# Attention then two MLPs, fp32 on one core: phi's positive part, the last keys' product and the row factors placed differently

## What was changed

- The positive part of phi, relu(q), is no longer written by ScalarE and then summed; instead GpSimd adds q to relu(-q), which is the same, one pass of 128 x 640 (phi_line), and ScalarE's exponential of the pair waits for it.
- The last 64 keys fill half a tile. Their probabilities are now copied into the other half (copy_end, GpSimd), the values' last 64 rows are doubled on the host, and VectorE subtracts only in partitions 64 to 127. One product of the stacked hi and lo parts stands for the two.
- The row factors R are turned right before the last phi tile, in the same bank, 128 columns on; both stand ahead of times_v(2). Four phi tiles and the last one are copied and split as one operation of 576 columns, after R's copy. R's place goes from the ring, which has ten places.
- The loads of the next pair are issued ahead of the row factors' round trip through DRAM.

```diff
-RING = (G, Q0, C00, C01, C10, R, C11, C2, C3, PHI, TAIL)
+RING = (G, Q0, C00, C01, C10, C11, C2, C3, PHI, TAIL)
-LAST_BANKS = {C00: 5, C01: 0, C10: 1, C11: 2, C2: 3, C3: 4, R: 3, PHI: 5, TAIL: 2}
-LAST_BEFORE = {C00: G, C3: Q0, R: C2, PHI: C00, TAIL: C11, Q0: C3}
+LAST_BANKS = {C00: 4, C01: 0, C10: 1, C11: 2, C2: 3, C3: 5, PHI: 4, TAIL: 5}
+LAST_BEFORE = {C00: G, C3: Q0, PHI: C00, TAIL: C3, Q0: TAIL}
...
@@ sync @@
             for g in range(3, PAIRS + 4):
+                if is_pair(g - 1):
+                    load_qk(g - 1)
+                    load_nat(g - 1)
                 if is_pair(g - 4):
                     spread_r(g - 4)
                 if g in (10, 12, 14):
                     load_weights(STAGES + (g - 10) // 2)
-                if is_pair(g - 1):
-                    load_qk(g - 1)
-                    load_nat(g - 1)
...
@@ gpsimd @@
+            def copy_end(p):
+                u = p % 2
+                pool.wait_ge(exp_done[LAST], p + 1)
+                pool.tensor_copy(prob[:, u, P_ALL - REST:P_ALL], prob[:, u, P_ALL - 2 * REST:P_ALL - REST]).then_inc(end_twice, 1)
...
+            def phi_line(p):
+                u = p % 2
+                pool.wait_ge(q_negated, p + 1)
+                if p >= 2:
+                    pool.wait_ge(turned[TAIL], p - 1)
+                q = nat[:, u, QT * P:2 * QT * P].rearrange("p (t c) -> p t c", t=QT)
+                pool.tensor_tensor(phi[:, u], q, phi_exp[:, :, :], ALU.add).then_inc(phi_line_done, 1)
...
                 if is_pair(g - 2):
                     phi_by_z(g - 2)
+                if is_pair(g - 1) and g >= 2:
+                    phi_line(g - 1)
                 if is_pair(g - 1):
                     round_vm(g - 1)
                 if is_pair(g - 2):
                     low_vm(g - 2)
+                    copy_end(g - 2)
                     factors(g - 2)
...
@@ tensor @@
-                elif before == R and q >= 0:
-                    pe.wait_ge(rounded[R], q + 1)
+                elif before in (PHI, TAIL) and q >= 0:
+                    pe.wait_ge(low_done[TAIL], q + 1)
...
                     if c == C3:
+                        pe.wait_ge(end_twice, p + 1)
...
-                elif c == R:
-                    pe.wait_ge(r_ready, p + 1)
-                    mm = pe.transpose(ps[0:2 * FULL + 1, at:at + P], r_nat[:, u, 0:2 * FULL + 1], ident[:, :])
...
                 else:
+                    pe.wait_ge(r_ready, p + 1)
+                    pe.transpose(ps[0:2 * FULL + 1, at + P:at + 2 * P], r_nat[:, u, 0:2 * FULL + 1], ident[:, :])
                     mm = pe.transpose(ps[:, at:at + P], phi[:, u, LAST, :], ident[:, :])
...
-                    for part, pt in enumerate((pt_hi, pt_lo)):
+                    for part, pt in enumerate((pt_hi, pt_lo)[0:1 if t == LAST else 2]):
...
                     first_values(g - 2, 0)
-                    turn(g - 2, R)
                     first_values(g - 2, 1)
...
                 if is_pair(g - 1):
                     scores(g - 1, 0)
                 if is_pair(g - 2):
+                    turn(g - 2, TAIL)
                     times_v(g - 2, 2)
-                    turn(g - 2, TAIL)
                     times_v(g - 2, 4)
                     times_v(g - 2, 3)
...
@@ scalar @@
-                elif c == PHI:
-                    cp = act.activation(phi_t_hi[:, 0:EDGE], ps[:, at:at + EDGE], ACT.Copy)
                 else:
-                    cp = act.activation(phi_t_hi[:, EDGE:S], ps[:, at:at + REST], ACT.Copy)
+                    cp = act.activation(phi_t_hi[:, :], ps[:, at:at + S], ACT.Copy)
...
-            def positive_q(p):
-                u = p % 2
-                if p >= 2:
-                    act.wait_ge(turned[TAIL], p - 1)
-                q = nat[:, u, QT * P:2 * QT * P].rearrange("p (t c) -> p t c", t=QT)
-                act.activation(phi[:, u], q, ACT.Relu).then_inc(phi_line_done, 1)
-
             def exp_q(p):
-                act.wait_ge(q_negated, p + 1)
+                act.wait_ge(phi_line_done, p + 1)
...
-                if is_pair(g - 2) and g > 2:
-                    positive_q(g - 2)
...
-                if is_pair(g - 3):
-                    round_chunk(g - 3, R)
...
                 if is_pair(g - 1):
                     negative_q(g - 1)
                 if is_pair(g - 3):
-                    round_chunk(g - 3, PHI)
+                    round_chunk(g - 3, R)
+                    round_chunk(g - 3, TAIL)
                 if is_pair(g - 2):
                     exp_rows(g - 2, 1, 0)
-                if is_pair(g - 3):
-                    round_chunk(g - 3, TAIL)
-                if is_pair(g - 2):
                     exp_rows(g - 2, 0, 0)
                     exp_rows(g - 2, 1, 1)
...
@@ vector @@
                     if c == C3:
-                        tt = dve.tensor_tensor(both(pt_lo, 4, EDGE, S), ps[:, at + 2 * P:at + 3 * P].rearrange("p (a q) -> p a q", a=2),
-                                               both(hi, 4, EDGE, S), ALU.subtract)
-                elif c == PHI:
-                    tt = dve.tensor_tensor(phi_t_lo[:, 0:EDGE], ps[:, at:at + EDGE], phi_t_hi.bitcast(F32)[:, 0:EDGE], ALU.subtract)
+                        tt = dve.tensor_tensor(both(pt_hi, 4, EDGE, S)[D:P], ps[D:P, at + 2 * P:at + 3 * P].rearrange("p (a q) -> p a q", a=2),
+                                               both(hi, 4, EDGE, S)[D:P], ALU.subtract)
                 else:
-                    tt = dve.tensor_tensor(phi_t_lo[:, EDGE:S], ps[:, at:at + REST], phi_t_hi.bitcast(F32)[:, EDGE:S], ALU.subtract)
+                    tt = dve.tensor_tensor(phi_t_lo[:, :], ps[:, at:at + S], phi_t_hi.bitcast(F32)[:, :], ALU.subtract)
...
@@ host @@
+    padded[0, :, S:] = padded[0, :, EDGE:S]
```

More of the change, by code:

```diff
@@ L175, in ring_at @@
         if p == PAIRS:
-            return 512 * LAST_BANKS[C3]
+            return 512 * LAST_BANKS[PHI]
         return 512 * (4 + (len(RING) * p + RING.index(c)) % 2)
@@ L196, in build @@
     cleared = semaphore("cleared")
-    zeros_ready = semaphore("zeros_ready")
+    end_twice = semaphore("end_twice")
     masks_step = semaphore("masks_step")
@@ L426, in phi_sum @@
                 pool.tensor_tensor(phi[:, u], phi[:, u], phi_exp[:, :, :], ALU.add).then_inc(phi_done, 1)
-            pool.memset(prob[:, :, P_ALL - D:P_ALL], 0.0).then_inc(zeros_ready, 1)
             pool.wait_ge(first_loaded, 16)
@@ L432, in _ @@
             pool.tensor_scalar(qk[:, 0, 0:EDGE], qk[:, 0, 0:EDGE], -0.125, 1.0, ALU.mult, ALU.mult).then_inc(q_scaled, 1)
+            phi_line(0)
             for g in range(1, PAIRS + 2):
@@ L672, in _ @@
             times_v(last, 1)
-            turn(last, R)
             turn(last, PHI)
+            turn(last, TAIL)
             times_v(last, 2)
-            turn(last, TAIL)
             pe.wait_ge(low_done[C01], PAIRS)
@@ L684, in _ @@
             first_rows(last)
-            pe.wait_ge(low_done[TAIL], PAIRS)
+            pe.wait_ge(low_done[C11], PAIRS)
             hidden(0, 2, 0)
@@ L689, in _ @@
                 if n == 1:
-                    pe.wait_ge(rounded[R], PAIRS)
+                    pe.wait_ge(low_done[C2], PAIRS)
                 if EARLY <= n + 2 < KF:
@@ L730, in exp_last @@
                 act.wait_ge(max_done[LAST], p + 1)
-                if p == 0:
-                    act.wait_ge(zeros_ready, 1)
                 if p >= 2:
@@ L756, in round_chunk @@
             def round_chunk(p, c):
-                at = ring_at(p, c)
-                act.wait_ge(turned[c], p + 1)
+                at = ring_at(p, PHI if c == TAIL else TAIL if c == R else c)
+                act.wait_ge(turned[TAIL if c == R else c], p + 1)
                 if c == R:
@@ L761, in round_chunk @@
                         act.wait_ge(r_sent, 16 * p)
-                    act.activation(r_turned[0:2 * FULL + 1, :], ps[0:2 * FULL + 1, at:at + P], ACT.Copy).then_inc(rounded[R], 1)
+                    act.activation(r_turned[0:2 * FULL + 1, :], ps[0:2 * FULL + 1, at + P:at + 2 * P], ACT.Copy).then_inc(rounded[R], 1)
                     return
@@ L855, in _ @@
             negative_q(0)
-            positive_q(0)
             exp_q(0)
@@ L919, in _ @@
             round_chunk(last, R)
-            round_chunk(last, PHI)
             round_chunk(last, TAIL)
@@ L1007, in split_chunk @@
             def split_chunk(p, c):
-                at = ring_at(p, c)
+                at = ring_at(p, PHI if c == TAIL else c)
                 dve.wait_ge(rounded[c], p + 1)
@@ L1118, in _ @@
                 if is_pair(g - 3):
-                    split_chunk(g - 3, PHI)
                     split_chunk(g - 3, TAIL)
@@ L1138, in _ @@
             x_rest(0, 0)
-            split_chunk(last, PHI)
             split_chunk(last, TAIL)
```

## The computation

```python
scores = scale * q @ k^T                      # B, H, S, D = 4, 8, 576, 64; scale = 1/8
scores = where(causal, -1e9, scores) - rowmax
a = exp(scores); a /= a.sum(-1) + 1e-9
local = a @ v
phi(x) = where(x > 0, x, exp(x) - 1) + 1      # = relu(x) + exp(-relu(-x))
mem_out = (phi(q) @ M_prev) / (phi(q) @ z_prev + 1e-6)
g = sigmoid(beta)
x = g * mem_out + (1 - g) * local             # -> 2304 tokens x 512
h = x @ w_in1;  x = elu(h) @ w_out1           # 512 -> 2048 -> 512
h = x @ w_in2;  out = (h * clip(h + 3, 0, 6) / 6) @ w_out2
```

## Where the time went without the edit

| | |
|---|---|
| time before, median of 3 runs | 1030.94 us (1030.71 to 1032.47) |
| the profiled execution | 1030.87 us, span 1029.1 us |
| TensorE matmul busy | 1010.4 us (98%) |
| VectorE / ScalarE / GpSimd busy | 629.6 / 320.3 / 169.9 us |
| GpSimd, ScalarE, TensorE busy in 130 to 150 us | 14.66 / 18.40 / 19.24 of 20 us |
| granted TensorE clock, 30 to 330 us | 1.00 |

### Its profile

The page is one execution under the profiler, slowest core; times in us unless marked ns, Lnnn a source line. Parts: engine busy times, 40 slices in busy tenths (PEclk is TensorE's granted clock), DMA queues, the critical chain, the costliest instruction groups (busy, mean ns, idle before and its releaser), DMA issues.

```text
span 1029.1 us, 13986 instructions
## 1 busy us (share of the span) xinstructions
PE 1010.4 (98%) x5216; PEld 820.4 (80%) x5216; DVE 629.6 (61%) x1170; ACT 320.3 (31%) x744; POOL 169.9 (17%) x240
## 2 busy tenths in 40 slices
PE   5999999999999999999999999999999999999998
PEld 3776667778888888888998888888888888888897
DVE  4888888888664444443445566755655655565565
ACT  5999999994322011211212233001000100100000
POOL 5577877770000000000000000000000000000000
PEclk8999999999999999999999999999999999999999
DMA  5443344312330000000000132000000100100010
GB/s 185 125 154 127 133 147 141 117 55 65 111 99 4 1 1 1 0 0 0 1 1 1 62 103 82 21 1 15 27 0 0 41 0 0 41 0 0 0 42 21
DMA packets 22161, 49.49 MB, mean 48 GB/s; under 512 B 5200, under 2 KB 5344, under 8 KB 22112
## 3 DMA queue, kind: packets, MB, share of 16 engines
q1 hardware_dynamic: 21968, 48.84, 14.5%
q10 hardware_dynamic: 144, 0.00, 0.0%
HBM read 44.04 MB, written 4.79 MB: 47 GB/s over the span
## 4 chain that ended last, share of the span: by engine, by line
PE 86%; ACT 7%; DVE 5%; issue 1%; DMA 0%; POOL 0%; DVEq 0%; ACTq 0%
PE ps L595 38%; PE ps L609 19%; PE ps L617 19%; ACT prob L743 3%; PE ps L481 3%; DVE x_all L1048 2%; PE ps L520 2%; PE ps L551 1%; ACT x_low L749 1%; PE ps L526 1%; DVE pt_lo L1015 1%; DVE neg_max L1001 1%; PE ps L484 1%; ACT phi_exp L791 1%; DVE x_all L1055 1%
## 5 line engine op out<-in xcount | busy, mean ns | idle before, releaser
L595 PE MATMUL ps<-x_hi,w 128*128 128x512 f32 (+1 forms) x1280 | 362.8, 368 | 0.0
L595 PEld LDWEIGHTS ps<-x_hi,w 128*128 128x128 f32 x1280 | 232.8, 189 | 40.9
L595 PE MATMUL ps<-x_lo,w 128*128 128x512 f32 (+1 forms) x640 | 235.4, 368 | 0.0
L609 PE MATMUL ps<-h_hi,w 128*128 128x512 f32 (+1 forms) x640 | 181.2, 368 | 0.0
L617 PE MATMUL ps<-w,h_hi 128*128 128x512 f32 x576 | 177.8, 390 | 0.0
L595 PEld LDWEIGHTS ps<-x_lo,w 128*128 128x128 f32 x640 | 120.6, 188 | 20.1
L609 PEld LDWEIGHTS ps<-h_hi,w 128*128 128x128 f32 x640 | 116.0, 189 | 19.9
L1092 DVE CAST h_hi<-act_tmp 128x512 fp32r<-128x512 f32 (+1 forms) x160 | 64.0, 400 | 110.5 <-PE ps L609 58.6
L838 ACT ACTIVATE act_tmp<-ps 128x512 f32<-128x512 f32 (+1 forms) x80 | 44.4, 555 | 275.7 <-PE ps L595 275.6
L617 PEld LDWEIGHTS ps<-w,h_hi 128*128 128x128 f32 x576 | 107.2, 188 | 21.6
L609 PE MATMUL ps<-h_lo,w 128*128 128x512 f32 (+1 forms) x320 | 117.7, 368 | 0.0
(11 more groups left out here) (122 smaller groups left out, 1164.8 us busy)
## 6 DMA issues: line engine op xcount, KB each, us to landing
nat<-nat_in SPq DMA_DIRECT2D x16, 768.0 KB, 4.4
qk<-qk_t SPq DMA_DIRECT2D x15, 608.0 KB, 4.1
stage<-w_in SPq DMA_DIRECT2D x32, 256.0 KB, 2.7
stage<-w_out SPq DMA_DIRECT2D x32, 256.0 KB, 3.0
out<-rows_out SPq DMA_DIRECT2D x18, 256.0 KB, 2.1
r_rows<-r_dram SPq DMA_DIRECT2D x32, 128.0 KB, 2.7
r_rows<-r_dram SPq DMA_DIRECT2D x32, 16.0 KB, 2.7
qk<-qk_t SPq DMA_DIRECT2D x1, 352.0 KB, 5.0
```

Of the source, the lines that this page charges most:

```text
L595: mm = pe.matmul(ps[:, bank:bank + width], w[:, n, wp, 0, cols], xp[:, m, 0:width], start=(m == 0 and part == 0), stop=(m == KM - 1 and pa ...
L609: mm = pe.matmul(ps[:, Y_AT + 512 * m:Y_AT + 512 * m + width], w[:, n, wp, 1, cols], hp[:, n % 2, 0:width], start=(n == 0 and part == 0), ...
```

## Expected

A loop through ScalarE, VectorE and TensorE was taken to bound the attention pairs; near +0.45 us a pair over 14 pairs gave about +6.3 us, less some 0.3 us in the last pair: 1036.5 us, range 1030.0 to 1040.5.

## Measured

The edit cost 4.3% of the run time.

| | before | after |
|---|---|---|
| time, median | 1031.33 us | 1075.28 us |
| ratio, 95% interval | | 1.0426 (1.0411 to 1.0442) |
| the profiled execution, its span | 1030.87 us, 1029.1 us | 1076.57 us, 1074.8 us |
| first matmul of the first MLP starts at | 235.45 us | 281.51 us |

The account below looks back on a forecast made before the run.

Parts of the forecast that it names:

- a loop through ScalarE, VectorE and TensorE: Attention pairs: a chain of waits through these three engines, not one full engine, sets the end; about 14 us a pair.
- The predicted loss of 0.45 us a pair: Attention pairs: +0.6 - 0.1 us on the loop, near +0.45 us a pair after overlap, about +6.3 us over 14 pairs.
- a wait of 0.36 us for the turned tail: ScalarE finishes relu(-q) at 142.61 us; the turned tail comes after the last scores and two more transposes, near 142.97.
- a separate copy of the factors and a longer merged copy: ScalarE: copies of 0.27 us (R) and about 0.67 us (merged) replace 0.49 and 0.20 us, 0.25 us more.
- less one transpose: TensorE's part of the loop: one transpose of 0.11 us goes before C3, a saving.
- GpSimd has room for the new pass and the small copy: GpSimd, busy 14.7 of 20 us, can take 1.6 us of phi_line and a small copy.
- The relu taken from ScalarE is worth nothing: The 0.74 us relu leaving ScalarE starts after x_low, beside VectorE's sums, so it is off the loop.
- The last pair's 0.3 us: The last pair gives back some 0.3 us through fewer products before the first MLP tile.
- The MLPs did stay as they were: MLP part, after the attention pairs: predicted to stay unchanged.
- The way to the other side: TensorE's own work is the limit, ScalarE's freed 0.74 us absorbs moved copies, 0.3 us of matmuls counts: 1027 us; faster 0.18.

## Review

### Why the prediction was wrong

The main cause is the order of the loads on SyncE's queue. With only that order changed in the old kernel the time was 1067.67 us against 1030.58; with only the load of nat moved back behind the row factors' trip, the changed kernel took 1036.14 us instead of 1075.28. 39 of the 44 us hang on that one place in one queue.

**The step that failed was a term left out.** The prediction summed what the change does on ScalarE, TensorE and GpSimd and gave the load order no term at all: not in the sum, not in the range, not among the ways to the other side. A move of an issue takes no engine's time, and the page of before shows no wait for these transfers. But the load of nat waits for GpSimd's split of v, and the sends of this queue leave in program order, so what stands behind the load waits with it. The copy of the factors ended at 46.27 us, the load of nat was released at 55.48, the factors left at 55.85. In the kernel before there was room (timeline):

```profile
138.69 0.29 SPq L300 DMA_DIRECT2D r_dram<-r_turned  x1
139.91 0.45 SPq L307 DMA_DIRECT2D r_rows<-r_dram  x1
...
141.69 0.60 SPq L308 DMA_DIRECT2D r_rows<-r_dram  x1
...
153.80 1.42 POOL L392 TENSOR_TENSOR x_all<-x_all,r_rows 128x576 f32<-128x576 f32 x1
```

It sent the factors at 138.69 us and used them 15.1 us later. The trip takes 3.0 us to its last issue and some 2.7 more to land, so an estimated 9.4 us were to spare. The later copy alone takes 4.0 of them (with nat behind the trip the use came 11.1 us after the send). The wait of 9.6 us ahead of the send, and a trip longer by 2.6 us right behind the big load, then took more than was left. In the old kernel with the new order the wait was 11.4 us (from 92.61 to 103.96) and was too long by itself. GpSimd uses the factors before it comes to its next split of v, so the send depends on the split, and a later split on the send. That is a closed loop through SyncE, DMA, GpSimd, VectorE and TensorE, 33.85 us for two pairs in the round followed above.

**What limits the attention part.** The prediction said: a loop through ScalarE, VectorE and TensorE. That held for the kernel before, and holds for the changed kernel with nat behind the trip. In the changed kernel it does not hold; there a longer loop took over, and the busy shares of all engines fell.

**The clock.** The prediction took the clock as whole. The long waits cost more than themselves. In the changed kernel TensorE sits idle for 3.50 us ahead of 87.12 us, and the granted clock behind that is half. The first line is from the timeline, the others are windows of 3 us (span, busy time of PE, PEld, DVE, ACT and POOL, then PEclk, DMA share, GB/s):

```profile
87.12 1.11 PE L536 MATMUL ps<-ident,prob 128*128 128x128 f32 x4 [3.50 <-DVE pt_lo L1007]
...
85.00:88.00 3.00, 0.88 (x4) 0.88 (x5) 2.86 (x7) 0.00 (x0) 3.00 (x5) 0.55 0.00 0
88.00:91.00 3.00, 3.00 (x9) 1.70 (x9) 1.67 (x4) 1.22 (x2) 2.92 (x9) 0.50 0.28 64
91.00:94.00 3.00, 3.00 (x18) 1.14 (x15) 2.22 (x4) 1.91 (x5) 2.52 (x2) 0.82 0.50 202
94.00:97.00 3.00, 3.00 (x25) 2.33 (x23) 2.60 (x5) 2.73 (x8) 0.00 (x0) 1.00 0.25 90
```

0.50 is 1.2 GHz, 1.00 is 2.4 GHz. The same three pieces of TensorE's work took 0.66, 0.97 and 1.06 us at the full clock (in the changed kernel with the old load order, where it was 1.00 throughout):

```profile
139.78 0.66 PE ps L536 x4
140.44 0.97 PE ps L492 x4
...
141.44 1.06 PE ps L497 x4
```

Here they took 1.11, 1.92 and 2.01 us, 2.35 us more in a loop of 33.85. Over seven such loops, for the 14 pairs, that makes an estimated 16 us of the 44, if all are like this one. No run removed the half clock and kept the late trip, so this share is read from the trace, not shown by an experiment. The Trainium skill, TensorE: Matmul & The Clock Gate, Part 1, calls the lower level the default that activity lifts; the trace agrees, 0.50 after the idle time and 1.00 again from 94 us.

**The predicted loss of 0.45 us a pair** (a wait of 0.36 us for the turned tail, a separate copy of the factors and a longer merged copy, less one transpose). The mechanism was right, the size too large: 0.30 us a pair. The prediction's own terms do not add up to it either: 0.36 + 0.25 - 0.11 is 0.50, not 0.45, and 14 pairs at 0.45 less 0.3 us give 1036.9 us, not 1036.5. With nat behind the trip, ScalarE waited 0.39 us for the turned tail and merged the copies in 0.62 us (0.67 had been put down), and its part, from the turned C3 to the end of x_low, grew from 6.02 to 6.49 us, 0.47 more. TensorE's part, from C10 to C3, fell from 4.72 to 4.53 us, 0.19, where 0.11 had been put down. VectorE's part stayed at 3.4 us. Fourteen pairs at 0.30 are 4.2 of the 5.4 us that this kernel is slower; where the other 1.2 us come from stays open. The 1036.5 us that the prediction gave lie beside the 1036.14 us of this run, but not of the change, and are no merit: the forecast was for a kernel with the load order left alone.

**GpSimd has room for the new pass and the small copy.** True only while its inputs are in time, and it is less room than the 14.7 of 20 us that the prediction named: the kernel before has 17.0 in the stretches 90 to 110 and 150 to 170 us. With nat behind the trip GpSimd is busy up to 19.0 of 20 us (170 to 190), and still waits 1 to 2.4 us a pair for TensorE. With q, k and nat all behind the trip it waited for q and k in 13 pairs, 18.6 us in all, and the kernel took 1045.32 us; giving the pass back to ScalarE returned 3.4 us of that, with intervals that overlap. So it is mostly the late q and k, not the pass: with q and k ahead and the pass kept, the time was 1036.14 us.

**The relu taken from ScalarE is worth nothing**, since it stood beside VectorE's part of the loop. With nat behind the trip the chain of waits runs as it did, past the place where the relu stood, and the 0.30 us that a pair grew are made up of other parts (0.47 more on ScalarE, 0.19 less on TensorE). That is read from the trace: no run put the relu back with the loop open and q and k in time. (Putting it back in the changed kernel moved the time only from 1075.28 to 1073.43 us, but there another loop set the period.)

**The last pair's 0.3 us** was not isolated. The MLPs did stay as they were (793.6 us before, 793.3 after).

**The way to the other side**, that TensorE's own work is the limit and the saved matmuls count, did not come about in any run: every kernel with part of the change was slower than the one before.

### What to carry to other kernels

Price a moved DMA issue like a moved instruction: list, for each issue in that queue, what its semaphore waits for and when that comes by the trace, and let everything behind it start no earlier. Then ask whether the late transfer feeds what releases the wait; if so the loop's length, not the transfer's, sets the period. In a queue shared by loads that wait for buffers and a round trip that is on time's edge, put first what is released first.

### What the runs showed of the hardware

A small trip, 9 rows (4.5 KB) out to DRAM and back spread over 128 partitions in four transfers, took 5.6 to 5.9 us from its first issue to the user's start where nothing large left ahead of it (the last pair but one of the five kernels that hold the change in part or whole): 1.2 us to the first read, 1.8 us of issues, 2.6 to 2.9 us back. Right behind the load of nat (768 KB) in the same queue it took 7.9 to 9.7 us: 3.5 to 4.6 us passed before the first read could be issued. Right behind q and k (608 KB) these were 3.0 to 3.7 us. In these runs a small transfer behind a large one in its queue was always the slower one.

Waits on TensorE of 1.8 to 4.4 us, once or twice in two pairs, were each followed by the half clock in the changed kernel. From 50 to 270 us that was an estimated 48 us at half clock in all (from the mean clock of stretches of 20 us), 6 us for each of eight waits. In the old kernel with the new load order a wait of 2.07 us did it (clock 0.50 from 103 to 105 us). That made a late transfer dearer than its own lateness.
